# Widening the inverse sums ahead of q's low part on POOL, and an fp32r mask in place of a bf16 one

### What is the reference?

```python
# attention, batch 4, heads 8, seq 576, head_dim 64, block-causal mask with blocks of 64
scores = q @ k.T / sqrt(64)
scores = where(block_i >= block_j, scores, -1e9)
attn = exp(scores - max(scores))
attn = attn / (sum(attn) + 1e-9)
x = attn @ v                      # -> 2304 tokens x 512
# SoLU layer, 512 -> 1024 -> 512
h = x @ w_in
ln = layer_norm(h * softmax(h)) * g_ln
x = ln @ w_out
# top-1 mixture of 8 experts, 512 -> 1024 -> 512
out[mask] = gate_w * eom * (relu(x[mask] @ w1[e]) @ w2[e])
```

### What was edited?

POOL's `widen` of the pair before moves from behind the first half of the values to the front of POOL's step, ahead of `low_q`, followed by a wait until it is done. The two operands of the mask matmul become fp32r. They are made as fp32 in a corner of `prob["D"]`, which is used later, and copied by POOL into the fp32r tiles; TensorE's first wait counts the two copies.

```diff
--- before.py
+++ after.py
@@ -79,8 +79,9 @@
         row_inv = sb("row_inv", [P, 2, 9], F32)
         inv_wide = sb("inv_wide", [P, 8, HD], F32)
         ident = const["ident"]
-        half_sel = sb("half_sel", [P, P], BF16)
-        mask_diag = sb("mask_diag", [P, MASK_BLOCK], BF16)
+        half_sel = sb("half_sel", [P, P], F32R)
+        mask_diag = sb("mask_diag", [P, MASK_BLOCK], F32R)
+        half_raw, mask_raw = prob["D"][:, 0:P], prob["D"][:, P:P + MASK_BLOCK]
 
         s_ps = psum("s_ps", [P, 4 * 512])
         t_ps = psum("t_ps", [P, 2, 512])
@@ -205,21 +206,24 @@
         def _(pool):
             g = nc.gpsimd
             g.memset(ident[:, :], 0.0).then_inc(consts, 1)
-            g.memset(half_sel[:, :], 1.0).then_inc(consts, 1)
-            g.memset(mask_diag[:, :], 0.0).then_inc(consts, 1)
+            g.memset(half_raw, 1.0).then_inc(consts, 1)
+            g.memset(mask_raw, 0.0).then_inc(consts, 1)
             pool.wait_ge(consts, 3)
             g.affine_select(out=ident[:, :], in_=ident[:, :], compare_op=ALU.not_equal, fill=1.0, base=0,
                             pattern=[[-1, P]], channel_multiplier=1).then_inc(consts, 1)
 
-            g.affine_select(out=half_sel[:, :], in_=half_sel[:, :], compare_op=ALU.is_ge, fill=0.0, base=0,
+            g.affine_select(out=half_raw, in_=half_raw, compare_op=ALU.is_ge, fill=0.0, base=0,
                             pattern=[[1, P]], channel_multiplier=-MASK_BLOCK).then_inc(consts, 1)
 
-            g.affine_select(out=mask_diag[:, :], in_=mask_diag[:, :], compare_op=ALU.is_gt, fill=MASKED,
+            g.affine_select(out=mask_raw, in_=mask_raw, compare_op=ALU.is_gt, fill=MASKED,
                             base=0, pattern=[[0, MASK_BLOCK]], channel_multiplier=1).then_inc(consts, 1)
             pool.wait_ge(consts, 6)
-            g.affine_select(out=half_sel[:, :], in_=half_sel[:, :], compare_op=ALU.is_ge, fill=0.0,
+            g.affine_select(out=half_raw, in_=half_raw, compare_op=ALU.is_ge, fill=0.0,
                             base=MASK_BLOCK - 1, pattern=[[-1, P]],
                             channel_multiplier=MASK_BLOCK).then_inc(consts, 1)
+            pool.wait_ge(consts, 7)
+            g.tensor_copy(half_sel[:, :], half_raw).then_inc(consts, 1)
+            g.tensor_copy(mask_diag[:, :], mask_raw).then_inc(consts, 1)
 
             def low_q(i, b):
                 pool.wait_ge(q_high, i + 1)
@@ -249,14 +253,15 @@
                 g.tensor_copy(inv_wide[:, :, :], row_inv[:, b, 0:8].unsqueeze(2).broadcast_to([P, 8, HD])).then_inc(widened, 1)
 
             def pair(p, b, *weights):
+                if not is_first(p):
+                    widen(p - 1, 1 - b)
+                    pool.wait_ge(widened, p)
                 if has(p + 1):
                     if not is_first(p):
                         pool.wait_ge(v_split[1], p)
                     low_q(p + 1, 1 - b)
                     pool.wait_ge(q_split, p + 2)
                 split_v(0, p)
-                if not is_first(p):
-                    widen(p - 1, 1 - b)
                 split_weights(p, b, *weights)
                 split_v(1, p)
 
@@ -569,7 +574,7 @@
                 values_hi(0, p, 1)
                 turn("M1", p, b)
 
-            pe.wait_ge(consts, 7)
+            pe.wait_ge(consts, 9)
             score_unit("L0", 0, 0)
             score_unit("M0", 0, 0)
             pair(0, 0)
```

### What did one profiled run look like?

How to read it: one execution, slowest core, us unless ns; L and a number is a source line. 1 busy time by engine, 2 the same in 40 slices (tenths; PEclk the granted TensorE clock), 3 DMA queues, 4 the chain that set the end, 5 groups by cost and what they waited for, 6 DMA issues and landing times. The chain is left out here.

```text
span 817.2 us, 15691 instructions
## 1 busy us (share of the span) xinstructions
PE 734.1 (90%) x4201; PEld 606.5 (74%) x4202; DVE 463.8 (57%) x1137; ACT 382.5 (47%) x822; POOL 241.1 (30%) x241
## 2 busy tenths in 40 slices
PE   3899999999987999999999986299999989999982
PEld 2787787778775788888888874278888878887871
DVE  3878788787854676757575762634431156253313
ACT  3778777888860232322323421244532265444335
POOL 0756666575734222222222251000100001011002
PEclk9999999999998999999999997599999999999996
DMA  6554636454300030000000030756261158171600
GB/s 157 119 144 105 154 89 155 105 141 119 95 9 16 1 116 27 21 17 26 13 26 13 27 116 27 232 187 242 89 209 40 39 184 298 32 252 52 227 34 9
DMA packets 33955, 80.97 MB, mean 99 GB/s; under 512 B 4784, under 2 KB 8880, under 8 KB 33904
## 3 DMA queue, kind: packets, MB, share of 16 engines
q1 hardware_dynamic: 29808, 69.58, 29.0%
q0 software_dynamic: 3520, 9.74, 3.1%
q10 hardware_dynamic: 576, 1.06, 0.4%
HBM read 68.51 MB, written 13.69 MB: 101 GB/s over the span
## 5 line engine op out<-in xcount | busy, mean ns | idle before, releaser
L1318 POOL DMA_INDIRECT out<-moe_y,moe_token x25 | 29.2, 1167 | 274.0 <-ACT moe_y L1347 273.5
L374 DVE TENSOR_REDUCE att_neg_max<-att_s_ps 128x1 f32<-128x512 f32 (+3 forms) x112 | 58.0, 542 | 42.2 <-PE att_s_ps L479 21.5
L1404 DVE TENSOR_TENSOR moe_ht_lo<-moe_ht_ps,moe_ht_hi 128x1024 fp32r<-128x1024 f32 x25 | 30.6, 1223 | 87.8 <-ACT moe_ht_hi L1341 87.8
L293 ACT CAST att_pt_hi<-att_t_ps 128x512 fp32r<-128x512 f32 (+2 forms) x128 | 58.0, 479 | 47.9 <-PE att_t_ps L503 42.3
L1485 PE MATMUL moe_h_ps<-w_hi,moe_x_hi 128*128 x168 | 69.0, 411 | 4.8 <-DVE moe_x_lo L1400 2.2
L1517 PE MATMUL moe_y_ps<-w_hi,moe_ht_hi 128*128 x168 | 68.2, 406 | 2.2 <-DVE moe_ht_lo L1404 2.2
L381 DVE TENSOR_TENSOR att_pt_lo<-att_t_ps,att_pt_hi 128x512 fp32r<-128x512 f32 (+2 forms) x128 | 66.7, 541 | 1.8 <-ACT att_pt_hi L293 1.4
L1485 PE MATMUL moe_h_ps<-w_lo,moe_x_hi 128*128 x168 | 67.1, 399 | 0.0
L1485 PE MATMUL moe_h_ps<-w_hi,moe_x_lo 128*128 x168 | 67.0, 399 | 0.0
L1517 PE MATMUL moe_y_ps<-w_hi,moe_ht_lo 128*128 x168 | 66.3, 395 | 0.0
L1517 PE MATMUL moe_y_ps<-w_lo,moe_ht_hi 128*128 x168 | 66.3, 395 | 0.0
(11 more groups left out here) (235 smaller groups left out, 1937.8 us busy)
## 6 DMA issues: line engine op xcount, KB each, us to landing
w_raw<-in_w SPq DMA_DIRECT2D x64, 512.0 KB, 5.6
att_k_raw<-in_kT SPq DMA_DIRECT2D x32, 288.0 KB, 4.5
att_q_raw<-in_qT SPq DMA_DIRECT2D x32, 288.0 KB, 4.3
moe_x_row<-routed SPq DMA_DIRECT2D x25, 258.0 KB, 3.2
att_v_raw<-in_v SPq DMA_DIRECT2D x32, 160.0 KB, 2.8
att_w_raw<-in_w_in SPq DMA_DIRECT2D x8, 256.0 KB, 4.1
att_w_raw<-in_w_out SPq DMA_DIRECT2D x8, 256.0 KB, 3.7
routed<-ffn_padding SPq DMA_DIRECT2D x4, 258.0 KB, 4.1
```

The source lines that it names most:

```text
L293: done = nc.scalar.copy(dst(pt_hi), src)
L374: done = v.tensor_reduce(neg_max[:, b, c:c + 1], score[u][:, c0:c0 + min(P * (i + 1), SEQ)], AX_X, ALU.max, negate=True)
L1318: g.indirect_dma_start(out, bass.IndirectOffsetOnAxis(ap=token[:, k:k + 1], axis=0), y[:, k % 2], None, bounds_check=TOKENS - 1, oob_is_er ...
L1404: v.tensor_tensor(ht_lo[:, :], ht_ps[:, :], ht_hi[:, :].bitcast(F32), ALU.subtract).then_inc(ht_lo_ready, 1)
```

### What were the times without the change?

| | |
|---|---|
| time, median of 3 | 819.12 us (818.87 to 819.96) |
| the profiled execution: time, span | 819.02 us, 817.2 us |
| PE busy | 734.1 us, 90% |
| DVE busy | 463.8 us, 57% |
| ACT busy | 382.5 us, 47% |
| POOL busy | 241.1 us, 30% |
| mean granted TensorE clock | 0.967 of full speed |

### Did it help?

The edit hardly moved the run time (-0.49%).

| | before | after |
|---|---|---|
| time, median | 819.11 us (818.87 to 819.96) | 815.09 us (814.62 to 816.26) |
| span of the profiled execution | 817.2 us | 812.8 us |
| ratio, 95% interval | | 0.9951 [0.9936, 0.9966] |

A forecast was written before the change was run, and what follows sets the result against it. TensorE was taken to bound the attention stage, busy 18 to 19 of every 20 us, with two stops per step. 819.1 less 5.5 for the wait, plus 0.3 for the mask, gave 813.9 us, range 810.5 to 818.5.

The forecast's parts named there:

- The main cause: Attention step: POOL's order makes TensorE wait 0.6 us for the wide inverse sums, 5.4 us over nine steps.
- What the widening costs at its new place: POOL, in front of q: 0.61 us of widening fits into 4.73 us idle, delaying neither q nor what follows.
- How much of the wait comes back: TensorE's wait, also bound by DVE's low part of D: 0.35 to 0.4 us per step, 5.3 to 6 us in 15.
- Whether the gain is kept behind the wait: After that wait: DVE's low part of C ends at 153.62, before TensorE wants it at about 153.9; gain kept.
- The mask: 128 mask matmuls of 64 columns on TensorE, now fp32r: priced at 0 to 0.5 us slower in all.
- The rival that didn't come: All 128 fp32r masks: 0.06 to 0.08 us more each, 8 to 10 us, ending near 822 us; slower 0.1.

### Why was the prediction right?

**The main cause.** POOL's late widening of the inverse sums held TensorE for 0.6 us in each attention step; moved to the front of POOL's step it comes out of that wait, and TensorE is held there for 0.3 us by DVE instead. TensorE's step fell from 14.101 to 13.798 us, 4.24 us in 14 steps, against 4.0 us measured between the medians. With the order changed and the mask left in bf16 the step was 13.796 us; with the mask changed and the order left it was 14.106. The whole gain of a step is the order's.

**What the widening costs at its new place: nothing on the path, as forecast.** I read from the profile that the sums were there 1.3 us before POOL could start on q, so that 0.61 us of widening fits in without delaying q. After the change POOL still idles 0.69 us between the two. One side effect was not foreseen: DVE's cast of q beside the widening takes 0.85 us and not 0.75, and q's low part starts 0.1 us later in the step. TensorE doesn't wait for that 0.1 us: from 40 us to the last D it waits for DVE's low parts alone.

**How much of the wait comes back: the term that was sized too large.** I said that 0.35 to 0.4 us of the 0.6 us comes back per step, since TensorE also needs DVE's low part of unit D (one of the six units of scores in a step), and that this makes 5.3 to 6 us in 15 steps. It came to 0.303 us in 14 steps. I had taken the distance between the two recorded ends, DVE's at 152.42 and POOL's at 152.80, as the gain, which holds only if TensorE starts equally soon behind either. It starts 0.05 us behind POOL's end (152.80 to 152.85) and 0.15 us behind DVE's (149.60 to 149.75), so of the 0.38 us 0.28 are left; DVE's low part also came 0.03 us earlier after the step's product D (8.98 us and not 9.01), which makes 0.31. And the last of the 15 steps gains nothing, for there the wait was DVE's, 0.71 us, before the change and after it. Of 5.5 us forecast as gain, 4.24 us came; the forecast of 813.9 us was 1.2 us too low, and 815.09 us lies within 810.5 to 818.5.

These are all the waits that the profile names for TensorE from 40 to 232 us, before and then after the change (total us, times, longest; the first of the 14 waits at L546 lies just before 40 us):

```profile
PE att_t_ps L541 <- POOL att_inv_wide L249: 8.4, 14, 0.6
PE att_o_hi L512 <- DVE att_pt_lo L381: 4.3, 14, 0.3
```

```profile
PE att_o_hi L517 <- DVE att_pt_lo L386: 4.7, 14, 0.4
PE att_t_ps L546 <- DVE att_pt_lo L386: 4.1, 13, 0.3
```

**Whether the gain is kept behind the wait: yes.** I had compared DVE's low part of unit C, done at 153.62, with the 153.9 at which TensorE would now ask for it, at the transposes of unit L1 (L508). The two waits left after the change, listed above, are at other instructions. From the transposes of the inverse sums to the next D TensorE takes 4.69 us before (152.85 to 157.54) and 4.67 after (149.75 to 154.42), so the gain is kept.

**The mask: 0 to 0.5 us slower was forecast; it is 0.005 us a step or less.** In the trace the fp32r weight load takes twice as long and the product is a little shorter. The mask's two operations before, then after (ns, minimum/median/maximum):

```profile
L486 PEld LDWEIGHTS att_s_ps<-att_mask_diag,att_half_sel x128: 95/96/146, 13.4 to 235.1; 128*128 128x128 bf16 x128
L486 PE MATMUL att_s_ps<-att_mask_diag,att_half_sel x128: 202/203/277, 13.4 to 235.1; 128*128 128x64 bf16 x128
```

```profile
L491 PEld LDWEIGHTS att_s_ps<-att_mask_diag,att_half_sel x128: 187/188/333, 12.5 to 230.4; 128*128 128x128 f32 x128
L491 PE MATMUL att_s_ps<-att_mask_diag,att_half_sel x128: 191/192/362, 12.9 to 230.5; 128*128 128x64 f32 x128
```

The busy time of PEld rises by 9.4 us (606.5 to 615.9) and the step doesn't feel it. The 92 ns more per load lie beside the product in front, and show only where that product has 128 columns. The score unit M0 shows both cases, a mask behind a product of 384 columns and one behind 128; before, then after:

```profile
154.69 0.42 PE L484 MATMUL att_s_ps<-att_k_hi,att_q_st 128*128 128x384 f32 x1
...
155.43 0.20 PE L486 MATMUL att_s_ps<-att_mask_diag,att_half_sel 128*128 128x64 bf16 x1
155.46 0.34 PE L512 MATMUL att_o_hi<-att_pt_hi,att_v_hi 128*64 128x320 f32 x1
```

```profile
151.55 0.42 PE L489 MATMUL att_s_ps<-att_k_hi,att_q_st 128*128 128x384 f32 x1
151.81 0.34 PE L490 MATMUL att_s_ps<-att_k_lo,att_q_st 128*128 128x384 f32 x1
151.98 0.19 PE L491 MATMUL att_s_ps<-att_mask_diag,att_half_sel 128*128 128x64 f32 x1
...
152.26 0.25 PE L491 MATMUL att_s_ps<-att_mask_diag,att_half_sel 128*128 128x64 f32 x1
152.34 0.34 PE L517 MATMUL att_o_hi<-att_pt_hi,att_v_hi 128*64 128x320 f32 x1
```

The unit takes 0.77 us before and 0.79 after: behind the 128-column product the next instruction comes 0.08 us after the mask and not 0.03. Units with 256 and 512 columns give 0.01 to 0.03 us back. The Trainium skill, TensorE: Matmul & The Clock Gate, section "Weight-path perf modes", says that the fast weight load is on for 128 weights of an input type other than FP32. The doubling of the load, 96 to 188 ns, agrees if fp32r counts as FP32 there, which the section doesn't say.

**The rival that didn't come.** The strongest way to the other side was a cost of 0.06 to 0.08 us more on each of the 128 masks, 8 to 10 us in all, which would have eaten the gain and ended near 822 us. With the mask alone changed the time was 1.0012 [0.9994, 1.0029] of the kernel before, and the step 0.005 us longer; 8 to 10 us, 1.0% and more, are outside that.

### What carries over to other kernels?

When an engine waits for a result that another engine had time to make much earlier, find the idle gap in front of that engine's long instruction and put the short one there; the gain is the wait less what the next condition still holds, read from the end of that condition's instruction plus the handover that this same pair of engines shows in the trace. A doubled weight load (96 to 188 ns) cost nothing behind products of 256 columns and more. For differences of half a per cent, compare the length of a repeated step in the traces, since the whole time moves by as much from run to run.

### What did the runs show of the hardware?

**POOL stands still beside DVE's low part of k, as its ends show.** With the widening behind q's low part it fell beside that DVE instruction, which takes 1.35 us and has two SBUF inputs, and the time of the widening went from 0.61 us to 1.74. These are the groups of that line with the widening in front of q and then behind q, 40 to 215 us (busy us, mean ns, idle before):

```profile
L253 POOL COPY att_inv_wide<-att_row_inv 128x512 f32<-128x512 f32 x13 | 7.9, 609 | 49.7 <-DVE att_row_inv L404 26.8 <-issue 22.9
```

```profile
L253 POOL COPY att_inv_wide<-att_row_inv 128x512 f32<-128x512 f32 x12 | 20.9, 1741 | 2.8 <-POOL att_q_st L230 2.8
```

In the other kernels the values' high part stands beside k's low part, and from 40 us on it takes 1.43 to 1.59 us there against 0.45 where it runs alone. DVE's instruction takes 1.35 us in all five traces. What tells standing still from running slowly is when POOL is through: the values' high part ends 0.30 to 0.31 us after DVE's instruction whether it started 0.21 us behind it (147.01 and 146.80 after the change, ends 148.45 and 148.15) or 0.08 us (149.70 and 149.62 before it, ends 151.28 and 150.97), and the widening 0.46 us after it (149.58 and 149.12). That is 0.15 us less than each takes alone. The Trainium skill, GPSIMD Engine Reference, section "Specifications", says that GpSimd shares its SBUF interfaces with VectorE and contends with VectorE instructions that run in a 2-port mode or have two SBUF inputs. The trace agrees, and gives the size: 1.0 to 1.1 us on an instruction of 0.45 or 0.61 us beside one of 1.35 us. The other way round DVE lost less: its cast of q took 0.85 us beside the widening and 0.75 without it.

**The whole time of one kernel spreads more than the step.** The kernel before took 814.52 to 820.61 us in 17 runs, with mean granted clocks of 0.975 at the low end and 0.964 at the high end, while its steps in the profiled execution agree within 0.05 us.
